# A third buffer for activated tiles in the last period, two tiles rounded together at its opening, and an earlier place for block 1's last convolution operation

## The edit

It has two parts. In the last period a third buffer joins the two of `hidden`: `prod_even`, a convolution buffer of 768 columns whose first 512 are taken. `bend` there waits for the `tile_lo` three tiles back instead of two, from tile 14 on. At that period's opening, `round_hi` and `tile_lo` of tile 13 are moved ahead of `bend` and `tile_product` of tile 14. In period 0 the 13 gaps for the convolution of block 1 are placed otherwise: (10, 1) and (7, 0) are left out, (3, 0) and (6, 0) taken, so that the last of the 17 operations, the sum, stands in (9, 1) instead of (10, 1). A gap (n, 0) lies between `tile_product(n)` and `tile_lo(n - 1)`, (n, 1) behind that `tile_lo`.

```diff
+        def opens_last(i, n):
+            return fixed(i, BLOCKS) and n == N1 + 2
+
+        def hidden_buf(i, n):
+            if fixed(i, BLOCKS) and n >= N1:
+                return prod_even[:, 0:COLS] if n % 3 == 2 else hidden[:, n % 3, :]
+            return hidden[:, n % 2, :]
...
             def bend(i, n):
                 g = tile_no(i, n)
-                buf = hidden[:, n % 2, :]
-                wait(act, s_hid_lo, g - 1)
+                buf = hidden_buf(i, n)
+                if fixed(i, BLOCKS) and n > N1 + 1:
+                    act.wait_ge(s_hid_lo, g - 2)
+                else:
+                    wait(act, s_hid_lo, g - 1)
+                if fixed(i, BLOCKS) and n == N1 + 2:
+                    act.wait_ge(s_conv, (BLOCKS - 1) * CONV_OPS)
...
                     bend(i, n)
-                    if n > tiles[0] or carried:
+                    if n > tiles[0] and not opens_last(i, n) or carried:
                         round_hi(i, n - 1)
+                    if opens_last(i, n + 1):
+                        round_hi(i, n)
...
-            conv1_gaps = sorted([(n, 1) for n in range(N1 - 1)] + [(7, 0), (9, 0)])
+            conv1_gaps = sorted([(n, 1) for n in range(N1 - 2)] + [(3, 0), (6, 0), (9, 0)])
...
                     tile_product(i, n)
                     between(i, n, 0)
-                    if n > tiles[0] or carried:
+                    if n > tiles[0] and not opens_last(i, n) or carried:
                         tile_lo(i, n - 1)
+                    if opens_last(i, n + 1):
+                        tile_lo(i, n)
                     between(i, n, 1)
```

More of the change, by code:

```diff
@@ L533, in round_hi @@
                 act.wait_ge(s_hidden, g + 1)
-                nc.scalar.copy(hid_hi[:, n % RING, :], hidden[:, n % 2, :]).then_inc(s_hid_hi, 1)
+                nc.scalar.copy(hid_hi[:, n % RING, :], hidden_buf(i, n)).then_inc(s_hid_hi, 1)
             def exponentials_rest(part):
@@ L815, in tile_lo @@
                 dve.wait_ge(s_hid_hi, tile_no(i, n) + 1)
-                nc.vector.tensor_tensor(hid_lo[:, n % RING, :], hidden[:, n % 2, :],
+                nc.vector.tensor_tensor(hid_lo[:, n % RING, :], hidden_buf(i, n),
                                         as_f32(hid_hi[:, n % RING, :]), ALU.subtract).then_inc(s_hid_lo, 1)
```

## The computation

```python
w = softmax(weight_gen)                    # over the 7 taps, for each token and head
x = causal_conv(x, w)                      # 2 x 4096 tokens, 192 features, 8 heads
g, v = x @ w_gate, x @ w_val               # layer 1: 192 -> 1536 twice
x = (g * sigmoid(g) * v) @ w_out           # 1536 -> 192
h = x @ w_in                               # layer 2: 192 -> 2048
out = (h * clip(h + 3, 0, 6) / 6) @ w2_out # 2048 -> 192
```

## The kernel as it stood

| what | value |
|---|---|
| median time | 1191.12 us |
| profiled execution: time, span | 1191.17 us, 1189.4 us |
| PE busy | 1181.1 us (99%) |
| PEld, DVE, ACT busy | 1056.0, 874.6, 633.2 us |
| granted TensorE clock | 1.0 of full in the mean, 9 in all 40 slices |
| chain that ended last | PE 97%, DVE 2%, ACT 1% |
| two-tile PE step late in the last period | 4.30 us (chain pieces at 1169.91 and 1174.21 us) |
| longest PE waits | 2.5 us (for the identity, at the start), 1.0, 0.5, 0.3, 0.3 us |

### Profiler output for the unedited kernel

One profiled execution on the slowest core, in us unless ns is written; L12 is line 12 of the kernel. 1 busy time (PEld: TensorE's weight loads), 2 busy tenths in 40 slices (PEclk: granted clock), 3 DMA queues, 4 the chain that ended last, 5 costly groups with the idle time before them and its releaser, 6 DMA issues.

```text
span 1189.4 us, 26101 instructions
## 1 busy us (share of the span) xinstructions
PE 1181.1 (99%) x10399; PEld 1056.0 (89%) x10399; DVE 874.6 (74%) x1336; ACT 633.2 (53%) x1101; POOL 37.9 (3%) x38
## 2 busy tenths in 40 slices
PE   8999999999999999999999999999999999999998
PEld 7988998888888999888898899989999899988876
DVE  8788877967768677786867769677696776864565
ACT  5556546365463645536455463654636456364555
POOL 5331000000000000000000000000000000000000
PEclk9999999999999999999999999999999999999999
DMA  7412030020301102020020200202012020100000
GB/s 197 131 41 66 1 79 1 15 65 1 78 1 28 52 4 76 1 61 19 7 73 1 63 17 11 69 1 78 1 16 63 1 78 1 28 19 5 11 10 18
DMA packets 77776, 44.28 MB, mean 37 GB/s; under 512 B 54260, under 2 KB 69876, under 8 KB 77552
## 3 DMA queue, kind: packets, MB, share of 16 engines
q1 hardware_dynamic: 77680, 42.82, 13.7%
HBM read 30.99 MB, written 11.80 MB: 36 GB/s over the span
## 4 chain that ended last, share of the span: by engine, by line
PE 97%; DVE 2%; ACT 1%; DMA 0%; SPq 0%; issue 0%; ACTq 0%
PE up_pair L984 36%; PE acc L999 24%; PE up_pair L990 18%; PE acc L1006 16%; DMA window<-in_x_dram 0%; DVE hid_lo L816 0%; ACT hidden L527 0%; DVE hidden L811 0%; PE acc L1296 0%; PE acc L1297 0%; PE acc L1298 0%; PE acc L1300 0%; PE acc L1301 0%; PE acc L984 0%; DVE up_pair L693 0%
## 5 line engine op out<-in xcount | busy, mean ns | idle before, releaser
L984 PE MATMUL up_pair<-in_hi,up_hi 64*128 64x512 f32 x1268 | 352.8, 388 | 0.3 <-ACT in_hi L542 0.3
L984 PE MATMUL up_pair<-in_lo,up_hi 64*128 64x512 f32 x1268 | 351.4, 386 | 0.0
L984 PE MATMUL up_pair<-in_hi,up_lo 64*128 64x512 f32 x1268 | 351.4, 386 | 0.0
L999 PE MATMUL acc<-hid_hi,dn_hi 64*128 64x512 f32 x862 | 333.0, 386 | 1.0 <-DVE hid_lo L816 1.0
L1006 PE MATMUL acc<-hid_hi,dn_tail 64*128 64x512 f32 x862 | 332.9, 386 | 0.0
L999 PE MATMUL acc<-hid_lo,dn_hi 64*128 64x512 f32 x862 | 332.9, 386 | 0.0
L1006 PE MATMUL acc<-hid_lo,dn_tail 64*128 64x512 f32 x862 | 332.9, 386 | 0.0
L999 PE MATMUL acc<-hid_hi,dn_lo 64*128 64x512 f32 x862 | 332.8, 386 | 0.0
L811 DVE SCALAR_TENSOR_TENSOR hidden<-hidden,up_pair 128x512 f32<-128x512 f32 x254 | 174.5, 687 | 189.7 <-ACT hidden L527 189.7
L816 DVE TENSOR_TENSOR hid_lo<-hidden,hid_hi 128x512 fp32r<-128x512 f32 x448 | 308.5, 689 | 1.9 <-ACT hid_hi L534 1.0
L527 ACT ACTIVATE hidden<-up_pair,half_col 128x512 f32<-128x512 f32 x254 | 175.0, 690 | 216.0 <-DVE hid_lo L816 157.5
(11 more groups left out here) (148 smaller groups left out, 1409.7 us busy)
## 6 DMA issues: line engine op xcount, KB each, us to landing
window<-in_x_dram SPq DMA_DIRECT2D x14, 960.0 KB, 5.4
out_dram<-out_rows SPq DMA_DIRECT2D x360, 16.0 KB, 1.5
turned_dram<-in_turned SPq DMA_DIRECT2D x56, 96.0 KB, 4.6
out_main<-turned_dram SPq DMA_DIRECT2D x14, 256.0 KB, 2.8
in_tail<-turned_dram SPq DMA_DIRECT2D x28, 128.0 KB, 3.0
stage<-in_moe_w_out_dram SPq DMA_DIRECT2D x7, 384.0 KB, 3.4
taps<-in_weight_gen_dram SPq DMA_DIRECT2D x1, 1456.0 KB, 6.6
stage<-in_moe_w_in_dram SPq DMA_DIRECT2D x4, 256.0 KB, 4.2
```

The source lines that it names most:

```text
L984: return nc.tensor.matmul(dst[:, :], w[lane[half], col:col + P], a[lane[half], :], start=first and product == 0, stop=False)
L999: return nc.tensor.matmul(acc[y][0], w[lane[half], k, :], a[lane[half], n % RING, :], start=half == LOW and product == 0 and k == 0, stop= ...
```

## On the chip

The kernel needs nearly the same time, 0.18% less.

| | before | after |
|---|---|---|
| median of 22 runs each | 1191.13 us | 1189.00 us |
| range | 1190.83 to 1192.47 us | 1188.52 to 1190.48 us |
| profiled execution: time, span | 1191.17 us, 1189.4 us | 1188.87 us, 1187.1 us |

The ratio is 0.9982, with a 95% interval of 0.9976 to 0.9988: 2.1 us faster, in the middle of the forecast range. The interval reaches to both sides of 0.2%, the mark at which the prediction divides its chances.

What follows compares the result with a forecast made beforehand. TensorE, busy for 99% of the span, bounds the kernel. Fewer waits give 1.9 to 2.0 us in the last period and 0.3 to 0.4 in period 0, sum 2.3: 1191.1 becomes 1188.8 us, 8 in 10 between 1188.0 and 1189.9.

Steps and rivals of the forecast that it cites:

- the first stop: Last period, before tile 13's down-projection: TensorE's wait of 0.96 us and its restart would go, counted as 1.2 us.
- The late stop: Last period, step starting at 1165.30, 4.73 us after the last instead of 4.30: gone with three buffers, 0.6 us.
- tile 4's product then ends near 31.0, still ahead of the TensorE step at 31.7: Period 0: the extra operation behind tile 3 delays VectorE by 0.95 us, without making TensorE wait for its bank.
- The other term: Period 0: block 1's sum, one tile earlier, ends near 48.4; the transposes' 0.33 us wait goes, 0.3 to 0.4 us.
- its strongest way to the other side: Period 0: two operations in tile 3's gap pair delay tile 4's product or weights' split, stop 1-3 us, giving 1191.6.

## Review

### Why the prediction was right, and where a step of it was not

It forecast 1188.8 us, and the kernel took 1189.0, 2.1 us less than the 1191.1 before.

**The main cause** is that TensorE, busy for 99% of the span, no longer stops in the last period for what ScalarE and VectorE make of each hidden tile. With the last period's part of the change alone (the third buffer, and tiles 12 and 13 rounded together) the kernel took 1188.84 us against 1191.12. From the last period's first up-projection to its first lone down-projection it is 28.06 us there and 28.11 with the whole change, instead of 29.94; the end behind it is 0.17 to 0.18 us shorter. That is 2.0 to 2.1 us, against a forecast of 1.9 to 2.0.

**Two stops, not the listed one.** The list of waits showed 1.0 us in that period, before the down-projection of tile 13, its second tile; this is the first stop. The late stop is at the step that needs the bank of tile 19. The prediction also counted a step of 4.73 us among steps of 4.30 and the restarts, and came to 1.2 and 0.6 us ahead of the lone down-projections. Measured, from the last period's first up-projection on: the step before the late stop starts after 11.71 us instead of 12.97, which is 1.26, and the rest of the 1.83 us, 0.57, comes from the late stop. The 0.96 us that the list gives for the first stop is less than the 1.26 it cost, and the late one stood in the list of the weight loads alone, with 0.47 us.

**Both halves were needed.** The joint rounding was to carry the opening and the third buffer the loop, in which each activation waits for the low part two tiles back. Rounding tiles 12 and 13 together with two buffers left took the kernel to 1189.75 us: the first stop was gone, but the loop of 2.05 us a tile stayed on the chain and stopped TensorE for tile 19's bank no shorter than before (that step came 4.84 us after the one before it, against 4.73 before the change and 4.30 without a stop). The third buffer with the old order took it to 1189.42: the late stop was gone, but tile 13's low part came behind tile 14's product, and of the first stop's 1.26 us only 0.80 were gone. Each alone gives more than half of the gain (by the traces 1.19 and 1.55 us of 2.05). Their gains don't add, because both shorten the same first stop.

**The step that failed: "tile 4's product then ends near 31.0, still ahead of the TensorE step at 31.7".** Period 0 was to give 0.3 to 0.4 us, from the transposes that no longer wait for block 1's sum, and the extra convolution operation behind tile 3's product was to be free. It was not. The delay was put at 0.95 us, the length of the operation; it was 1.6 us, since tile 2's low part, pushed on by it, began while GpSimd's difference ran and took 1.38 us instead of 0.68. The product came to 14.72 us behind the first up-projection (31.36 - 16.64). The step starts 14.56 behind it (31.42 - 16.86 before), not at 31.7, which is near a piece of the chain (31.66) and not the step's start; and what needs the bank is the step's weight load, 14.34 behind it (31.20 - 16.86). With a delay of 0.95 us alone the product would have come to 14.1 us (30.02 - 16.86 before, and 0.95), still in time; the lengthened low part is what made it late. TensorE lost 0.33 us there. The other term was too small: with that operation moved from behind tile 3 to behind tile 7, which left the stop out and the sum as early, period 0 was 0.55 us shorter than before. So the early sum is worth 0.55 us (the list of waits gave 0.33 for that stop), and the place behind tile 3 costs 0.35; 0.2 us stays. The 0.33 us are what the prediction named as its strongest way to the other side, a stop of 1 to 3 us in period 0, at a tenth to a third of the size it gave. That the total came so near the forecast is in part luck, as the two errors of period 0 have opposite signs.

The lengthening agrees with the Trainium skill, SBUF — State Buffer, section "SBUF: two separate sides": a VectorE operation with two SBUF inputs and a GpSimd operation that reads SBUF share one pair of ports as a lock for a whole instruction, and the one that comes second waits. Here the low part, with both inputs in SBUF, ends 0.55 us after GpSimd's difference in all five places of the trace after where it came second.

**What the times can't carry.** The new gaps alone took 1190.83 us against 1190.97, and with the one operation moved 1190.70; both intervals include no change. The 0.20 and 0.55 us are read from traces, one execution each. For them speaks that period 0 took 40.17 or 40.18 us in all four executions with the old gaps and 39.96 or 39.97 in both with the new ones. The time to the first up-projection varied from 16.56 to 17.10 us, and that of periods 1 to 15 from 1090.43 to 1090.70, each more than the 0.20 us.

### What to carry to other kernels

When the busiest engine is full but for a few stops, cut the trace at the same instructions in both kernels and compare the stretches: a stop shows there with its restart, and also the stops that the list of waits leaves out because the matmul's weight load took them. In a loop of two engines over two buffers the operations can stand one after the other, here 2.05 us a tile for activation, product and low part; a third buffer lets it run at the pace of the busier engine, here 1.2 us a tile on VectorE. But the order of the work at the opening must also bring forward what the full engine asks for first. Before moving a VectorE operation into an early gap, look at what it pushes on: a difference of two SBUF tiles that slides under a difference on GpSimd costs nearly the remainder of that one as well (0.70 us of 0.83 here).

### What the runs showed of the hardware

- VectorE's difference of two SBUF tiles (128x512) takes 0.68 us alone. Five times in the trace after it started during a GpSimd difference, and took 0.75, 1.38, 1.14, 1.60 and 1.44 us. The second (28.52 to 29.90) ended 0.55 us behind GpSimd's end; the third and fourth are the rows here, and GpSimd's operations beside them ended at 33.94 and 37.79 us, again 0.55 us earlier:

```profile
33.35 1.14 DVE L833 TENSOR_TENSOR hid_lo<-hidden,hid_hi 128x512 fp32r<-128x512 f32 x1
...
36.74 1.60 DVE L833 TENSOR_TENSOR hid_lo<-hidden,hid_hi 128x512 fp32r<-128x512 f32 x1
```

  The products, which read one input from PSUM, kept 0.67 to 0.69 us, and the convolution operations, which do so too, 0.94 to 0.96. The other way round GpSimd was the longer one: its difference takes 1.29 us alone; started 0.25 us or more before the end of such a low part it took 1.45, 1.41 and 1.56 us (at 23.92, 26.02 and 34.09 us), and ended 1.16 to 1.17 us behind the low part's end each time.
- Matmuls on 64 rows run here in two lanes side by side (x2 in the rows). After a stop of TensorE the first two matmuls of a lane stood 0.34 us apart instead of 0.23, whether the stop was 0.96 us long or so short that no idle time was listed (31.41 and 31.75 us above). The same 0.34 stands, without a stop, where matmuls on 128 rows give way to those on 64 (56.60 and 56.94 us after).
